# A two-stage kernel: where weight chunks and clock-keeping products are put, and attention levels worked in two halves

### Which function is being tuned?

```python
for t in range(S):                                   # S = 768, 4 batches, 8 heads, D = 48
    ar, ai = (a_re_n[:, :, t, :, None], a_im_n[:, :, t, :, None])   # a scaled to |a| <= 0.999
    new_re = ar * S_re - ai * S_im
    new_im = ar * S_im + ai * S_re
    kv = np.einsum('bhd,bhe->bhde', k[:, :, t], v[:, :, t])
    S_re, S_im = (new_re + kv, new_im)
    y[:, :, t] = np.einsum('bhd,bhde->bhe', q[:, :, t], S_re)
...
xn = x / np.sqrt(np.mean(x * x, axis=-1, keepdims=True) + 1e-06) * rms_g      # 3072 x 384
g = xn @ w_gate                                      # 384 x 1536
x = (g * (1.0 / (1.0 + np.exp(-g))) * (xn @ w_val)) @ w_out
...
h = np.maximum(np.maximum(x @ w1, x @ w2), x @ w3)   # 384 x 768 each
return h @ w_out
```

### Which lines change?

- `keep_clock` is called with 2 products in slots without a chunk (4 in a level slot without one) and 2 in slots with one. Ten of its products are put before the polar form's last steps of the first period, once V_RDEN is done, and 18 stand where there were 8 before period 0.
- The 36 chunks move from slots 4 to 11 and 17 to 24 (periods 0, 1) and 4 to 7 (period 2) to slots 4 to 10 and 17 to 23, and 3 to 10. ScalarE writes the high part of a chunk one chunk ahead.
- Each level is signalled, scaled and waited for in two halves of four heads. The masked copy stays one instruction.
- At the sixth level (blocks of 32) the products load 32 key tokens of each band as weights instead of 64.
- `SHARES` and the slots of many steps of the polar form, of the normalisation and of ScalarE's copies are changed; the first period's cosine and sine are computed sine first; the product and the reduction for the diagonal come later.

```diff
-KEEP = 4
+KEEP, KEEP_LEVEL, KEEP_SPLIT = 2, 4, 2
 SPLITS, at = {}, 0
-for period, slot, count in [(u, n, 1) for u in (0, 1) for n in (*range(4, 12), *range(17, 25))] + [(2, n, 1) for n in range(4, 8)]:
+for period, slot, count in [(u, n, 1) for u in (0, 1) for n in (*range(4, 11), *range(17, 24))] + [(2, n, 1) for n in range(3, 11)]:
     SPLITS[period, slot] = (at, count)
     at += count
...
-SHARES = (5, 6, 6, 8, 8, 9, 4, 5, 7, 4, 3, 5, 6)
+SHARES = (8, 7, 3, 7, 10, 5, 7, 9, 3, 7, 6, 7, 2)
+LAST_STEPS = 15
...
-        def scaled_halves(l, sides):
+        def scaled_halves(l, sides, part):
 
             h = 1 << l
-            rows, heads_and_blocks = [2 * H * P, D2], [2 * h, H * (BAND >> l)]
-            return bass.AP(tensor=QK_T[:].tensor, offset=(h, H * P)[sides[0]],
+            rows, heads_and_blocks = [2 * H * P, D2], [2 * h, H // 2 * (BAND >> l)]
+            return bass.AP(tensor=QK_T[:].tensor, offset=part * H // 2 * P + (h, H * P)[sides[0]],
...
+                    nc.scalar.activation(T2[:], FR[:], ACT.Sin, scale=-2 * SIN_PI).then_inc(pol_a, 1)
+                    dve_done(V_FRAC1)
                     nc.scalar.activation(T1[:], FR[:], ACT.Abs).then_inc(pol_a, 1)
...
-                    raw, hi, lo = chunks[n]
-                    if n % 12 == 0:
-                        act.wait_ge(weights_in[n // 12], 16)
-                    nc.scalar.activation(hi, raw, ACT.Copy).then_inc(chunk_hi, 1)
+                    for m in range(n + 1 if n else 0, min(n + 2, len(chunks))):
+                        raw, hi, lo = chunks[m]
+                        if m % 12 == 0:
+                            act.wait_ge(weights_in[m // 12], 16)
+                        nc.scalar.activation(hi, raw, ACT.Copy).then_inc(chunk_hi, 1)
...
-                    dve.wait_ge(lev_ready, LEVELS * g + 1 + l)
-                    if l == 0:
-                        dve.wait_ge(tr_copied, n_tr(g) + 6)
-                    else:
-                        dve.wait_ge(totals, LEVELS * g + l)
-                        dve.wait_ge(scaled, LEVELS * g + l)
-                    qk = scaled_halves(l, sides_needed(g, l))
-                    tt(qk, qk, totals_of_other_half(l, sides_needed(g, l)), ALU.mult).then_inc(scaled, 1)
+                    for part in range(2):
+                        dve.wait_ge(lev_ready, 2 * (LEVELS * g + l) + part + 1)
+                        if l == 0:
+                            dve.wait_ge(tr_copied, n_tr(g) + 5 + part)
+                        else:
+                            dve.wait_ge(totals, LEVELS * g + l)
+                            dve.wait_ge(scaled, 2 * (LEVELS * g + l))
+                        qk = scaled_halves(l, sides_needed(g, l), part)
+                        tt(qk, qk, totals_of_other_half(l, sides_needed(g, l), part), ALU.mult).then_inc(scaled, 1)
...
-                    if l == 0:
-                        pe.wait_ge(tr_copied, n_tr(g) + 4)
-                    else:
-                        pe.wait_ge(scaled, LEVELS * g + l)
-                        if l == 1:
-                            pe.wait_ge(tr_copied, n_tr(g) + 5)
-                        else:
-                            pe.wait_ge(lev_copied, MASKED * g + l - 1)
                     for h in range(H):
+                        part = h // (H // 2)
+                        if h % (H // 2) == 0:
+                            if l == 0:
+                                pe.wait_ge(tr_copied, n_tr(g) + 4)
+                            else:
+                                pe.wait_ge(scaled, 2 * (LEVELS * g + l - 1) + part + 1)
+                                if l == 1:
+                                    pe.wait_ge(tr_copied, n_tr(g) + 5)
+                                else:
+                                    pe.wait_ge(lev_copied, MASKED * g + l - 1)
                         if l == MASKED:
                             m = mm(pL[0:BAND, l % 2, h * BAND:(h + 1) * BAND], KT[:, h, 0:BAND], QT[:, h, BAND:P],
                                    start=True, stop=True)
-                            continue
-                        for band in range(2):
-                            cols = slice(band * BAND, (band + 1) * BAND)
-                            m = mm(pL[cols, l % 2, h * HALF:(h + 1) * HALF].rearrange("p (n x) -> p n x", x=x), KT[:, h, cols],
-                                   QT[:, h, cols].rearrange("p (n two x) -> p n two x", two=2, x=x)[:, :, 1, :],
-                                   start=True, stop=True)
-                    m.then_inc(lev_ready, 1)
+                        else:
+                            for band in range(2):
+                                cols = slice(band * BAND, (band + 1) * BAND)
+                                rows = slice(band * BAND, band * BAND + (HALF if x == HALF else BAND))
+                                m = mm(pL[rows, l % 2, h * HALF:(h + 1) * HALF].rearrange("p (n x) -> p n x", x=x), KT[:, h, rows],
+                                       QT[:, h, cols].rearrange("p (n two x) -> p n two x", two=2, x=x)[:, :, 1, :],
+                                       start=True, stop=True)
+                        if h % (H // 2) == H // 2 - 1:
+                            m.then_inc(lev_ready, 1)
...
-                    if u < 2 or u == 2 and slot < PREP:
-                        keep_clock(2 if split_chunks(u, slot) else KEEP)
+                    if u * SLOTS + slot < 2 * SLOTS + PREP:
+                        keep_clock(KEEP_SPLIT if split_chunks(u, slot) else KEEP_LEVEL if LEVEL0 <= slot % 13 < OUTPUT else KEEP)
...
+                if slot == LAST_STEPS:
+                    pe.wait_ge(pol_v, V_RDEN)
+                    keep_clock(10)
                 polar(0, slot)
-            keep_clock(8)
+            keep_clock(18)
```

More of the change, by code:

```diff
@@ L52 @@
 SIN_PI = float(np.nextafter(np.float32(PI), np.float32(0)))
[L55 to L58, removed]
+V_SIGN, V_POWER, V_FLIP, V_DEN0, V_PROD, V_RECIP2, V_RECIP3, V_RECIP0, V_RECIP1, V_REST, V_RMEPS, V_CORR, V_RDEN0 = range(1, 14)
+V_DEN, V_MAG, V_ERR, V_RDEN, V_RATIO, V_THETA, V_DECAY, V_FRAC0, V_QK, V_FRAC1, V_QDECAY, V_DIAG = range(14, 26)
+V_ALL = V_DIAG
+G_QCOS0, G_QSIN0, G_KCOS1, G_QSIN1, G_KCOS0, G_QCOS1, G_KSIN1, G_KSIN0 = range(1, 9)
 G_ALL = G_KSIN0
-A_SQRE, A_SQIM, A_ABS, A_SQRT, A_SQROOT, A_LOSS, A_ATAN, A_TURN0, A_TURN1, A_ABSFRAC, A_COS, A_SIN = range(1, 13)
-A_ALL = A_SIN
+A_SQRE, A_SQIM, A_ABS, A_SQRT, A_SQROOT, A_LOSS, A_ATAN, A_TURN0, A_TURN1, A_SIN, A_ABSFRAC, A_COS = range(1, 13)
+A_ALL = A_COS
 EPS = 1e-6
@@ L185, in attention_and_mlp1 @@
         TOT += [sb(f"TOT{1 << l}", [D2, H, P >> l])[:] for l in range(4, LEVELS + 1)]
+        gain = sb("gain", [P, KC])
         U = row(17)[0:D2, 0:HD].rearrange("p (h d) -> p h d", h=H)
@@ L201, in attention_and_mlp1 @@
         R0, R1, R2 = (sb(n, [P, TPU])[:] for n in ("R0", "R1", "R2"))
+        right_angle = sb("right_angle", [P, 1])
         spread = X1[:, 0, :]
@@ L250, in attention_and_mlp1, with totals_of_other_half @@
         block = mem.enter_context(nc.Block())
-        def scaled_halves(l, sides):
+        def scaled_halves(l, sides, part):
             h = 1 << l
-            rows, heads_and_blocks = [2 * H * P, D2], [2 * h, H * (BAND >> l)]
-            return bass.AP(tensor=QK_T[:].tensor, offset=(h, H * P)[sides[0]],
+            rows, heads_and_blocks = [2 * H * P, D2], [2 * h, H // 2 * (BAND >> l)]
+            return bass.AP(tensor=QK_T[:].tensor, offset=part * H // 2 * P + (h, H * P)[sides[0]],
                            ap=[rows, [H * P - h, len(sides)], heads_and_blocks, [1, h]])
-        def totals_of_other_half(l, sides):
+        def totals_of_other_half(l, sides, part):
             h, tot = 1 << l, TOT[l]
-            return bass.AP(tensor=tot.tensor, offset=tot.offset + sides[0],
-                           ap=[list(tot.ap[0]), [1, len(sides)], [2, H * (BAND >> l)], [0, h]])
+            return bass.AP(tensor=tot.tensor, offset=tot.offset + part * H // 2 * (P >> l) + sides[0],
+                           ap=[list(tot.ap[0]), [1, len(sides)], [2, H // 2 * (BAND >> l)], [0, h]])
         def sides_needed(g, l):
@@ L475, in polar @@
                     nc.scalar.activation(T2[:], AI[:], ACT.Square).then_inc(pol_a, 1)
+                if slot == 4:
                     act.wait_ge(a_in, 64 * u + 64)
@@ L478, in polar @@
                     nc.scalar.activation(T3[:], AR[:], ACT.Abs).then_inc(pol_a, 1)
-                if slot == 4:
                     dve_done(V_POWER)
                     nc.scalar.activation(T2[:], T1[:], ACT.Sqrt).then_inc(pol_a, 1)
-                if slot == 7:
+                if slot == 6:
                     act.wait_ge(pol_a, A_ALL * u + A_SQRT)
@@ L485, in polar @@
                     nc.scalar.activation(S2[:], T2[:], ACT.Square).then_inc(pol_a, 1)
-                if slot == 15:
+                if slot == 17:
                     dve_done(V_CORR)
@@ L491, in polar @@
```

(80 more changed lines are left out.)

8 lines of the change are left out of this document (1 added, 7 removed).

### What does the profiler show before the change?

How to read it: one execution, slowest core, us unless ns; L and a number is a source line. 1 busy time by engine, 2 the same in 40 slices (tenths; PEclk the granted TensorE clock), 3 DMA queues, 4 the chain that set the end, 5 groups by cost and what they waited for, 6 DMA issues and landing times. The chain is left out here.

```text
span 1348.6 us, 26938 instructions
## 1 busy us (share of the span) xinstructions
PE 1278.2 (95%) x11248; PEld 1043.3 (77%) x11248; DVE 821.5 (61%) x1156; ACT 576.3 (43%) x1072; POOL 98.6 (7%) x174
## 2 busy tenths in 40 slices
PE   1898989999999999999999999999998999999999
PEld 0777778777777777777777787777786788888888
DVE  6675858787786878797787868754432333222322
ACT  2656564534555454544455454433422222122121
POOL 0111111000101010010101010000000000000000
PEclk9899999999999999999999999999999999999999
DMA  9212020301222030301222030202100211011000
GB/s 288 41 31 54 21 64 8 75 11 31 48 54 54 8 76 8 91 17 25 54 54 54 12 73 7 54 10 98 48 24 11 72 48 36 12 47 42 6 24 24
DMA packets 157882, 61.11 MB, mean 45 GB/s; under 512 B 127169, under 2 KB 155457, under 8 KB 157761
## 3 DMA queue, kind: packets, MB, share of 16 engines
q1 hardware_dynamic: 154304, 54.67, 16.3%
q10 hardware_dynamic: 3456, 4.72, 1.0%
HBM read 45.22 MB, written 14.16 MB: 44 GB/s over the span
## 5 line engine op out<-in xcount | busy, mean ns | idle before, releaser
L1180 PE MATMUL psum<-wg_hi,w_hi 128*128 128x512 f32 x648 | 200.9, 391 | 4.4 <-DVE wg_hi L1145 4.4
L916 PEld LDWEIGHTS psum<-QK_T 96*64 96x64 f32 x4608 | 146.5, 138 | 60.2 <-issue 31.2
L916 PE MATMUL psum<-QK_T 96*64 96x32 f32 x4608 | 162.6, 224 | 7.0 <-DVE QK_T L769 6.9
L1180 PEld LDWEIGHTS psum<-wg_hi,w_hi 128*128 128x128 f32 x648 | 122.3, 189 | 30.1 <-DVE wg_hi L1145 4.8
L1151 DVE TENSOR_TENSOR max<-max,psum 128x512 f32<-128x512 f32 x36 | 24.8, 688 | 176.4 <-ACT max L1114 176.4
L1180 PE MATMUL psum<-wg_hi,w_lo 128*128 128x512 f32 x324 | 126.8, 392 | 0.0
L769 DVE TENSOR_TENSOR QK_T<-QK_T,work 96x1024 f32<-96x1024 f32 x72 | 87.8, 1219 | 32.7 <-PE psum L916 32.2
L577 ACT ACTIVATE h_hi<-SG 128x512 fp32r<-128x512 f32 x72 | 45.5, 632 | 143.8 <-DVE SG L824 143.8
L573 ACT ACTIVATE SG<-psum 128x512 f32<-128x512 f32 x72 | 42.8, 595 | 146.7 <-PE psum L993 146.4
L981 PE MATMUL psum<-h_hi,wo_hi 128*128 128x512 f32 x216 | 91.8, 425 | 5.6 <-DVE h_lo L828 5.5
L769 DVE TENSOR_TENSOR QK_T<-QK_T,TOT 96x1024 f32<-96x1024 f32 (+1 forms) x72 | 82.1, 1141 | 19.1 <-PE psum L911 14.8
(11 more groups left out here) (157 smaller groups left out, 2500.8 us busy)
## 6 DMA issues: line engine op xcount, KB each, us to landing
work<-in_a_re SPq DMA_DIRECT2D x24, 192.0 KB, 3.2
work<-in_a_im SPq DMA_DIRECT2D x24, 192.0 KB, 3.7
work<-in_q SPq DMA_DIRECT2D x24, 192.0 KB, 4.0
work<-in_k SPq DMA_DIRECT2D x24, 192.0 KB, 3.8
work<-in_v SPq DMA_DIRECT2D x24, 192.0 KB, 3.9
y_dram<-Y SPq DMA_DIRECT2D x48, 96.0 KB, 2.0
X<-y_dram SPq DMA_DIRECT2D x12, 384.0 KB, 3.5
X<-x_dram SPq DMA_DIRECT2D x12, 384.0 KB, 4.5
```

Source lines behind the costliest of these rows:

```text
L916: m = mm(pL[cols, l % 2, h * HALF:(h + 1) * HALF].rearrange("p (n x) -> p n x", x=x), KT[:, h, cols], QT[:, h, cols].rearrange("p (n two x ...
L1180: m = mm(pH[:, 3 * (j % 2) + b, :], w, x[:, c, :], start=(n == 0), stop=(n == 3 * KC - 1))
```

### What were the times without the change?

| what | value |
|---|---|
| time, median of 3 | 1351.65 us |
| profiled execution | 1350.4 us, span 1348.6 us |
| TensorE busy | 1278.2 us (95%) |
| VectorE busy | 821.5 us (61%) |
| ScalarE busy | 576.3 us (43%) |
| TensorE busy, 0 to 30 us | 1.54 us |
| TensorE and VectorE busy, 120 to 180 us (attention, no MLP yet) | 54.25 and 46.40 us of 60 |
| TensorE and VectorE busy, 600 to 800 us (attention and MLP) | 197.10 and 156.43 us of 200 |

### What happened to the run time?

The kernel now needs 2.5% less time.

The changed kernel takes 1316.8 us (median of 4, 1315.12 to 1322.06) against 1351.64 us for the kernel before in the same session; the ratio is 0.9752, with a 95% interval of 0.9732 to 0.9772. It is 2.5% faster. The profiled executions have spans of 1320.3 and 1348.6 us, 28.3 us apart, both at a mean granted clock of 0.990. The profiled execution of the changed kernel is the slowest of its four; the other three, at 0.994 and 0.995, took 1315.12 to 1316.87 us. So some 6 of the 35 us between the medians go with the granted clock and not with work that the profiles show.

What follows compares the result with a forecast made beforehand. The prediction took TensorE to set the time from the first transposes on. Savings of 6 (start), 17 (first four tiles), 1 (fifth) and 5 us (sixth level) sum to 29 us, so 1322.5 us, between 1308 and 1337.

Steps and rivals of the forecast that it cites:

- The first phase: First four tiles: fewer clock-keeping products, one chunk less and shorter high-part waits save 17 us; the fifth tile saves 1 us.
- the warning that not all of it stays: First four tiles: of 5.2 us removed per tile, 4.2 should stay, since copies and transposes still form a chain.
- The later tiles: With the MLP running: only less TensorE work counts; the sixth level gives 5 us over 24 tiles, halves nothing.
- The term for the weights: Sixth level: the weight load probably counts; half of it may save 0.2 to 0.5 us a tile, 5 us over 24.
- The halves: Later tiles: halves cure a TensorE wait of 3 us in 200, hardly there, and cost VectorE one instruction more per level.
- The start: Up to the first sums and transposes: ten clock-keeping products in TensorE's idle time raise the clock, saving 6 us.
- The rival: First five tiles: gaps bring TensorE to half clock, pure products cost some 40 us more, about 1362 us; chance slower 0.04.

### Why was the prediction right, and where it was not?

The prediction was 1322.5 us, between 1308 and 1337; the kernel took 1316.8 us. The direction and the size were right: 29 us forecast, 35 us measured. The main cause of the measured outcome is that TensorE, which sets the time of the first five tiles, was relieved of about a third of its clock-keeping products and of its waits for ScalarE's high parts. Those edits alone, put into the kernel before, gave 18 of the 34 us by the ratios, and together with the smaller weight loads of the sixth level 25 us. Of the remaining 8 us most goes with the granted clock, which was 0.994 or 0.995 in three of the changed kernel's four executions and 0.987 to 0.992 in those with these two parts alone. By time times clock, an estimate of the time at full clock, 3 us remain for the halved levels, the new order of steps and shares and the new start together.

**The first phase (expected: 17 us in four tiles and 1 in the fifth).** Between the first tile's output and the fifth's the time fell from 149.2 to 129.7 us, 19.5 us, at a granted clock of 1.00 in both. In the traces, 46 clock-keeping products fewer save 9.7 us from start to start, waits fell by 8.9 us (from 16.4 to 7.5), and the sixth level in four tiles gave 1.7 us, 20.3 us in all. The schedule alone (products, chunks, high parts) gave 16.4 us of the 19.5. The mechanism held, and so did the warning that not all of it stays: putting two more products back in each slot without a chunk added 9.7 us of products but only 6.0 us of time, as 3.1 us of waits went away.

**The later tiles (expected: 5 us from the sixth level, nothing from halves).** The term for the weights was sized too low. From start to start the level fell from 1.05 to 0.63 us, 0.42 us in each of 24 tiles or 10 us. The prediction named 0.2 to 0.5 us a tile, and its sum took 0.2. Undoing it cost 11 us (9.3 us at the same clock), and adding it to the schedule alone gave 7 us. In ns for each instruction that is 33 and 20, 13 ns for 32 weight columns less. A single weight load took 138 ns with 64 columns and 112 ns with 32, in the traces' means. The Trainium skill, "TensorE: Matmul & The Clock Gate", section on LDWEIGHTS, says that the time of a weight load goes by its columns, at the columns divided by 1.2 in ns, which would be an estimate of 27 ns for 32 columns. The trace agrees: a load became 26 ns shorter. Only half of that reached the time from start to start, where one load of 138 ns began every 33 ns and so overlapped others.

**The halves (the step that failed).** The prediction said that working in halves cures a wait that TensorE hardly has, 3 us in 200. That was read from the order of work before, where it nearly holds: in that order, with the schedule and the smaller weights, the kernel took 1323.62 us without halves and 1322.69 us with them at the same clock of 0.992. But the change has another order. In that new order, with whole levels, TensorE waited 9.7 us for scaled keys in the 19 later tiles against 2.5 us with halves, 7.1 against 5.7 us for the MLP's low parts and 5.7 against 4.1 us for VectorE's normalisation; the kernel took 1337.6 us by the median, and 13.3 us more than the changed kernel between two traces at the same clock of 0.990. So the new order and start with whole levels cost 10 to 12 us (1335.08 against 1323.57 us at 0.991), the halves in it give 13 us back, and the pair is worth some 1 to 4 us on top of the schedule and the smaller weights: 1.5 us between the traces (spans of 1321.8 and 1320.3 us, at 0.992 and 0.990), 4 us by these spans times their clocks, and 3 us by time times clock over all executions; the kernel before differs by 1 us between the sessions compared. That is smaller than what these runs can settle, and its place in the work isn't shown. Which of the moved steps or shares makes the waits wasn't tried. The prediction had priced neither the new order nor its need for the halves; that the two nearly cancel was luck for its sum.

**The start (expected: 6 us; the other step that failed).** It gave 0.4 us up to the first tile's output. The prediction took the ten products to fit in idle time. They started at 25.59 us, when the step that they wait for was done, ran for 4.4 us at the pace of the lower clock (0.22 us an instruction, against 0.12 later) and kept TensorE until 29.99 us, 1.5 us past the time at which the first sum began before. The faster second pair of sums (0.88 and 0.81 us instead of 1.62 and 1.49) won that back and little more. Then the transposes of the first keys had to wait 2.37 us for VectorE, in whose new order these keys come late, and the clock was granted at 0.50 again during the next transposes (1.91 us, as before). The four kernels with the old start reached the first tile's output at 68.5 to 70.4 us, the four with the new one at 69.9 to 71.0 us.

**The rival (gaps drop the clock, 1362 us).** It didn't happen in that size. Before and after, tiles 2 to 5 have a mean granted clock of 1.00, with waits of 1.2 us and less in them. But two of the other kernels with fewer clock-keeping products show it once each: with 64 key tokens as weights in the changed kernel, and with the schedule and the smaller weights in the kernel before, the clock fell to 0.50 for some 10 us in the fifth tile. It took 38.4 us in the first, 4.6 us more than in the changed kernel, and 38.1 us in the second, 3.2 us more than with halves added. So the risk was there, at about a tenth of the price. Whether the missing products brought these two falls isn't shown.

The total came out near the forecast because misses cancelled, which was luck. Of the 28.3 us between the traces, the start gave 5.6 us less than forecast, tiles 2 to 5 1.5 us more and the rest 3.4 us more. The median lies 6 us below the forecast; the traced execution, at the clock of the kernel before, lies at 1322.06 us.

### What carries over to other kernels?

Read the worth of an edit from the order of work it will run in, not from the one it replaces: here a wait of 4.7 us looked like nothing to cure, and the same cure was worth some 13 us once other steps had moved. Products that only keep a clock up are TensorE work like any other while TensorE is the limit, but count on less than their full time, since here about a third of it was filling waits. To warm the clock in idle time, count the time of the products at the lower clock and start them that much ahead; otherwise they push out what they were to speed up. When several small edits are judged, time pairs as well as single ones. And before a few us are credited to an edit, put executions of the same granted clock side by side: here 6 us that halves seemed to cost were gone at the same clock.

### What did the runs show of the hardware that was not expected?

TensorE's granted clock also fell right after stretches in which TensorE had no idle time. Two stretches of the kernel before, one behind the other (length, busy time of PE, PEld, DVE, ACT, POOL with instructions, granted clock, DMA share, GB/s):

```profile
880.00:886.00 6.00, 6.00 (x87) 5.23 (x87) 4.07 (x5) 2.68 (x4) 0.90 (x4) 1.00 0.01 3
886.00:890.00 4.00, 4.00 (x27) 2.77 (x25) 1.10 (x4) 1.62 (x3) 0.00 (x0) 0.57 0.00 0
```

From 870 to 880 us TensorE was busy for 10.00 us too. What such a fall costs shows in the fifth tile. With 64 key tokens as weights at the sixth level it took 38.4 us instead of 33.8:

```profile
166.30:204.70 38.40, 35.53 (x396) 30.00 (x394) 26.66 (x46) 21.11 (x45) 3.65 (x7) 0.87 0.23 47
```

The changed kernel in the same tile, with the same 396 instructions:

```profile
165.90:199.70 33.80, 30.85 (x396) 26.08 (x394) 25.82 (x45) 20.90 (x45) 3.66 (x7) 1.00 0.25 54
```

Instructions and waits are nearly the same, and the weights cost 0.42 us, so about 4 us of that tile is the clock. Here TensorE had been less busy ahead of the fall, 3.91 of 5 us from 175 to 180 us; but the changed kernel was busy for only 2.91 of 4 us from 176 to 180 us, and no fall followed. In the run with the schedule and the small weights alone, the same tile is longer in the same way (38.1 us, at a clock of 0.88, beside 34.9 us with halves). Later than the fifth tile such stretches lie mostly at other places in each trace (one between 1018 and 1047 us is in all of them), and they set a floor of some us for what one profile or one median can tell: the 19 later tiles, which the schedule's edits leave untouched, took 721.1 us in the kernel before and 714.4 us with the schedule alone, at clocks of 0.99 and 1.00. What sets the falls off isn't shown by these runs.
